# Parting the second half of w_in inside and right behind the last expert, with four banks for h in the last layer

**Profile.** The page is one execution under the profiler, slowest core; times in us unless marked ns, Lnnn a source line. Parts: engine busy times, 40 slices in busy tenths (PEclk is TensorE's granted clock), DMA queues, the critical chain, the costliest instruction groups (busy, mean ns, idle before and its releaser), DMA issues.

```text
span 785.2 us, 15875 instructions
## 1 busy us (share of the span) xinstructions
PE 750.1 (96%) x5503; PEld 701.6 (89%) x5503; DVE 666.6 (85%) x1683; ACT 501.0 (64%) x912; POOL 379.6 (48%) x548
## 2 busy tenths in 40 slices
PE   7899999999999999899999999999988999999997
PEld 5788898898888888799999999999977898898996
DVE  4999999999999999976676667676688999888885
ACT  6677776666677775475444444554578778677674
POOL 4656566545558785354000000001079978676774
PEclk9999999999999999989999999999999999999999
DMA  9930000800000303005566667587640002001001
GB/s 190 208 128 14 3 15 1 229 15 3 15 1 15 109 2 108 2 28 202 169 209 204 208 205 243 169 213 201 154 156 13 2 1 81 1 1 40 1 1 40
DMA packets 59853, 70.63 MB, mean 90 GB/s; under 512 B 21858, under 2 KB 39522, under 8 KB 59780
## 3 DMA queue, kind: packets, MB, share of 16 engines
q1 hardware_dynamic: 58340, 64.98, 29.2%
q0 software_dynamic: 1440, 4.72, 1.8%
HBM read 55.53 MB, written 14.16 MB: 89 GB/s over the span
## 4 chain that ended last, share of the span: by engine, by line
PE 56%; DVE 27%; issue 5%; POOL 5%; ACT 4%; DMA 2%; DVEq 0%; SPq 0%; ACTq 0%; POOLq 0%
PE bank L1711 15%; PE bank L1712 15%; PE bank L1713 15%; DVE best L879 9%; DVE pairs L881 6%; PE bank L1566 3%; DVE best L900 3%; DVE pairs L862 3%; DVE pairs L898 3%; PE bank L1542 2%; PE bank L1532 2%; DMA raw_last<-in_moe_w_in 1%; DVE joined L909 1%; DMA k_rows<-in_k 1%; PE bank L1516 1%
## 5 line engine op out<-in xcount | busy, mean ns | idle before, releaser
L1175 DVE RECIPROCAL r<-c 128x384 f32<-128x384 f32 x48 | 122.4, 2551 | 19.2 <-POOL c L815 18.6
L879 DVE MAX8 best<-pairs 128x8 f32<-128x288 f32 x288 | 116.7, 450 | 0.0
L1248 ACT ACTIVATE probsT<-bank 96x768 f32<-96x768 f32 x72 | 58.1, 807 | 90.4 <-PE bank L1549 88.0
L1566 PE MATMUL bank<-v_rows,probsT 96*128 96x65 f32 (+1 forms) x960 | 106.6, 264 | 2.6 <-ACT probsT L1248 2.5
L1566 PEld LDWEIGHTS bank<-v_rows,probsT 96*128 96x128 f32 (+1 forms) x960 | 102.8, 182 | 6.7 <-ACT probsT L1248 5.5
L881 DVE MATCH_REPLACE8 pairs<-best,pairs 128x288 f32<-128x288 f32 x216 | 95.5, 450 | 0.0
L1378 ACT ACTIVATE hTh<-bank 128x288 fp32r<-128x288 f32 x64 | 26.4, 413 | 103.7 <-PE bank L1713 101.9
L793 POOL DMA_INDIRECT x_rows_of_others<-slots_out,slot_index_of_others x3 | 3.9, 1304 | 181.1 <-DMA slots_out<-y_blocks 180.5
L685 POOL TENSOR_TENSOR pairs<-scores 128x288 int32<-128x288 int32 x72 | 57.7, 801 | 65.5 <-ACT scores L1234 65.1
L1067 DVE TENSOR_TENSOR wl<-raw,wh 128x1024 fp32r<-128x1024 f32 x60 | 73.1, 1218 | 18.0 <-ACT wh L1356 17.8
L815 POOL TENSOR_TENSOR c<-c,h 128x384 f32<-128x384 f32 x48 | 48.7, 1015 | 59.9 <-ACT h L1452 59.9
(11 more groups left out here) (183 smaller groups left out, 2249.8 us busy)
## 6 DMA issues: line engine op xcount, KB each, us to landing
raw<-in_moe_w SPq DMA_DIRECT2D x15, 2048.0 KB, 8.8
slots_in<-zeros SPq DMA_DIRECT2D x18, 256.0 KB
slot_rows<-slots_in SPq DMA_DIRECT2D x28, 144.0 KB, 8.8
slots_out<-y_blocks SPq DMA_DIRECT2D x28, 144.0 KB, 8.1
v_rows<-in_v SPq DMA_DIRECT2D x16, 144.0 KB, 4.7
out_rows<-out_rows SPq DMA_DIRECT2D x9, 256.0 KB, 2.4
q_rows<-in_q SPq DMA_DIRECT2D x8, 256.0 KB, 3.0
raw<-in_moe_w SPq DMA_DIRECT2D x4, 512.0 KB, 9.3
```

Source lines behind the costliest of these rows:

```text
L879: ins = nc.vector.max(best, cur)
L1175: nc.vector.reciprocal(rS[x][:], cS[x][:]).then_inc(s_d2, 1)
L1248: nc.scalar.activation(pT[x % 2][:], turned(x)[0:KP, 0:KJ * P], ACT.Exp, scale=SCALE).then_inc(s_ex, 1)
L1566: last = nc.tensor.matmul(dst[r_, :], pT[x % 2][:, j * P + r_.start:j * P + r_.stop], vn[:, bb * H + h, j, :], start=(j == 0), stop=(j == ...
```

**Starting point.**

- median time: 787.95 us
- profiled execution: 787.04 us, span 785.2 us, granted clock 0.992
- TensorE busy: 750.1 us (96%)
- VectorE busy: 666.6 us (85%)
- ScalarE busy: 501.0 us (64%)
- GpSimd busy: 379.6 us (48%)
- reciprocal of the last layer: 122.4 us, 48 of 2551 ns

**Reference program.**

```python
# mixture: N, D, E, F = 1152, 512, 8, 1024; capacity 288; expert_idx = argmax(x @ w_gate)
h = np.maximum(np.einsum('ecd,edf->ecf', disp, w1), 0.0)
y = np.einsum('ecf,efd->ecd', h, w2)
out[i] = gate_w[i] * y[expert_idx[i], pos[i]]      # for the tokens that are kept
# last layer: w_in is 512 x 2048, w_out 2048 x 512
h = x @ w_in
h2 = h * h
h3 = h2 * h
P = a[0] + a[1] * h + a[2] * h2 + a[3] * h3
Q = 1.0 + np.abs(b[0]) * np.abs(h) + np.abs(b[1]) * h2
g = P / (Q + 1e-06)
return g @ w_out
```

**Modification.** Half two of w_in is loaded into raw[0] during the last expert, as soon as the first half has been parted from it, and behind the store of expert 6's rows. Its pieces are cut by the columns f instead of by d, so that a piece can overwrite what the expert's later steps no longer read: two of them are parted at steps 6 and 7, one right behind the expert (its low part by GpSimd), one behind the rows of y. The pieces of the first halves move together to make room. The second half of w_out is loaded as before, but its pieces are parted at other steps. h of the last layer goes through a ring of four banks throughout (before: five, then three), and the transposes of x2 use one bank, at steps 6, 8, 10 and 12 instead of 10 to 13.

```diff
--- before.py
+++ after.py
@@ -143,11 +143,11 @@
         slot_col = at("slots_of_rows", o_a + 41472, [P, SB])
         idx_o = at("slot_index_of_others", o_a + 41536, [P, TG], U32)
         taken = at("token_of_slot", o_a + 18432, [KP, SB, GN], F32R)
-        yT = at("y_last_T", 2 * SLOT, [P, DC, CAP])
+        yT = at("y_last_T", o_a, [P, DC, CAP])
         yh = at("y_last_high", 3 * SLOT, [KP, SB, DM], F32R)
         yl = at("y_last_low", 3 * SLOT + SB * DM * 4, [KP, SB, DM], F32R)
         yf = at("y_last_rows", o_raw + 2 * RAW - SB * DM * 4, [KP, SB, DM])
-        raw_1 = [at(f"raw_last{i}", (2 + i) * SLOT + RAW, [P, W4]) for i in range(2)]
+        raw_1 = at("raw_last", 3 * SLOT + RAW, [P, W4])
         x2r = at("x2_rows", o_a + 24576, [P, TG, DM])
         orow = [at(f"out_rows{i}", o_a + 30720 + i * 2048, [P, DM]) for i in range(TG)]
         TB = GN * 4
@@ -274,8 +274,8 @@
         s_w2d = sem("w2_step")
         s_wh = sem("weights_high")
         s_wl = sem("weights_low")
-        s_tb = [sem(f"t_bank_filled{i}") for i in range(2)]
-        s_tf = [sem(f"t_bank_free{i}") for i in range(2)]
+        s_tb = sem("x2_turned")
+        s_tf = sem("x2_parted")
         s_xh = sem("xT_high")
         s_xl = sem("xT_low")
         s_xt = sem("xT_turned")
@@ -294,7 +294,7 @@
         s_yl = sem("y_last_low_made")
         s_yf = sem("y_last_rows_made")
         s_y7 = sem("y_last_out")
-        s_u1 = [sem(f"raw_last_in{i}") for i in range(2)]
+        s_u1 = sem("raw_last_in")
         s_wlp = sem("weights_low_by_pool")
         s_g2 = [sem(f"x2_rows_in{i}") for i in range(TG)]
         s_x2h = sem("x2T_high")
@@ -465,12 +465,8 @@
                 if 0 <= x < NH:
                     TK[x, st] = len(TK) + 1
 
-        def t_use(c):
-
-            return c % 2, c // 2
-
         G_AT = (1, 2, 3)
-        T_AT = (10, 11, 12, 13)
+        T_AT = (6, 8, 10, 12)
 
 
         Y_BANK = (6, 7, 0, 1)
@@ -480,21 +476,28 @@
             return b[0:KP, 0:SB * P].rearrange("m (k d) -> m k d", k=SB)
 
 
-        H2_FIRST = Y_BANK + (2,)
+        T_BANK = 6
 
         def h2_bank(m):
 
-            return bank(H2_FIRST[m % 5] if m < 10 else (m - 10) % 3)
+            return bank((2, 7, 0, 1)[m % 4] if m else T_BANK)
 
         def h2_steps_before(m):
 
-            return 0 if m < 5 else m - 4 if m < 10 else m - 2
-
-
-
-        HIGH_AT = {0: (0, 2), 2: (0, 3), 5: (1, 0), 6: (1, 1), 8: (1, 2), 10: (1, 3)}
-        LOW_BY_DVE = {1: (0, 2), 6: (1, 0), 9: (1, 2)}
-        LOW_BY_POOL = {3: (0, 3), 7: (1, 1), 11: (1, 3)}
+            return max(m - 3, 0) if m > 4 else 0
+
+
+
+
+        LAST_PIECES = {0: ((0, 0),), 1: ((0, 1), (0, 2)), 2: ((0, 3),), 3: ((1, 0), (1, 1)), 4: ((1, 2),), 5: ((1, 3),),
+                       6: ((2, 0),), 7: ((2, 1),)}
+        HIGH_AT = {4: 0, 6: 1, 8: 2, 10: 3}
+        LOW_BY_DVE = {7: 1, 12: 3}
+        LOW_BY_POOL = {5: 0, 9: 2}
+
+        def by_f(t, c):
+
+            return t.rearrange("p (d f) -> p d f", d=DC)[:, :, c * (F // NQ):(c + 1) * (F // NQ)]
 
 
 
@@ -506,7 +509,7 @@
 
         def x2_bank(g, d):
 
-            return bank(2 + d) if g == 0 else bank(6 + t_use(4 * g + d)[0])
+            return bank(2 + d) if g == 0 else bank(T_BANK)
 
         def x_step(first):
 
@@ -569,8 +572,8 @@
 
             def load_unit(e, which):
 
-                if isinstance(e, int) and (e == E or e == 0) and which == 0:
-                    load_in_blocks(raw[0], w_in[:, 0:F] if e else w1[0], s_raw[0])
+                if isinstance(e, int) and (e >= E or e == 0) and which == 0:
+                    load_in_blocks(raw[0], w_in[:, (e - E) * F:(e - E + 1) * F] if e else w1[0], s_raw[0])
                     return
                 if not isinstance(e, int):
                     src = (w1, w2)[which][bass.ds(e, 1)].rearrange("o (c p) f -> p (o c) f", p=P)
@@ -611,10 +614,11 @@
                     if not first:
                         sp.wait_ge(s_xt, e * DC)
                     load_rows(e + 1)
-                if not last:
-                    sp.wait_ge(s_wl, e * 8 + 4)
-                    load_unit(e + 2, 0)
-                if not first:
+                if last:
+                    store_rows(e - 1)
+                sp.wait_ge(s_wl, e * 8 + 4)
+                load_unit(e + 2, 0)
+                if not first and not last:
                     store_rows(e - 1)
                 if not last:
                     sp.wait_ge(s_wl, e * 8 + 8)
@@ -628,10 +632,8 @@
             for e in (E - 2, E - 1):
                 expert(e, False, e == E - 1)
 
-            sp.wait_ge(s_h, E * FC)
-            load_in_blocks(raw_1[0], w_in[:, F:2 * F], s_u1[0])
             sp.wait_ge(s_yp, DC)
-            sp.dma_start(raw_1[1][:].rearrange("p (c f) -> p c f", c=FC), wout_unit(1)).then_inc(s_u1[1], 16)
+            sp.dma_start(raw_1[:].rearrange("p (c f) -> p c f", c=FC), wout_unit(1)).then_inc(s_u1, 16)
             for i in range(TG):
                 sp.wait_ge(s_g1[i], 16)
             sp.wait_ge(s_yf, DC)
@@ -795,11 +797,15 @@
                     in_=ys[0:SLOTS - CAP + 1, :], in_offset=bass.IndirectOffsetOnAxis(ap=idx_o[:, t:t + 1], axis=0),
                     bounds_check=SLOTS - CAP, oob_is_err=False).then_inc(s_g1[t], 16)
 
-            def low_piece(which, c):
-
-                pool.wait_ge(s_wh, 8 * E + NQ * which + c + 1)
-                nc.gpsimd.tensor_tensor(piece(wl[2 + which], c), piece(raw_1[which], c), piece(wh[2 + which], c).bitcast(F32),
-                                        ALU.subtract).then_inc(s_wlp, 1)
+            pool.wait_ge(s_wh, 8 * E + 3)
+            nc.gpsimd.tensor_tensor(by_f(wl[2], 2), by_f(raw[0], 2), by_f(wh[2], 2).bitcast(F32), ALU.subtract
+                                    ).then_inc(s_wlp, 1)
+
+            def last_low_piece(c):
+
+                pool.wait_ge(s_wh, 8 * E + NQ + c + 1)
+                nc.gpsimd.tensor_tensor(piece(wl[3], c), piece(raw_1, c), piece(wh[3], c).bitcast(F32), ALU.subtract
+                                        ).then_inc(s_wlp, 1)
 
             def gather(t):
 
@@ -827,7 +833,7 @@
                 rational(m)
                 g, f = divmod(m, FC2)
                 if m in LOW_BY_POOL:
-                    low_piece(*LOW_BY_POOL[m])
+                    last_low_piece(LOW_BY_POOL[m])
                 if f in G_AT and g < NG - 1:
                     pool.wait_ge(s_y7, 16)
                     pool.wait_ge(s_x2l, 4 * g + 4)
@@ -1067,6 +1073,12 @@
                 nc.vector.tensor_tensor(piece(wl[slot], c), piece(raw[which], c), piece(wh[slot], c).bitcast(F32),
                                         ALU.subtract).then_inc(s_wl, 1)
 
+            def low_piece_by_f(n, c):
+
+                dve.wait_ge(s_wh, n + 1)
+                nc.vector.tensor_tensor(by_f(wl[2], c), by_f(raw[0], c), by_f(wh[2], c).bitcast(F32), ALU.subtract
+                                        ).then_inc(s_wl, 1)
+
             def low_piece_by_blocks(n, slot, c):
 
                 dve.wait_ge(s_wh, n + 1)
@@ -1120,12 +1132,18 @@
                                                    hTh[f % 2][:].bitcast(F32), ALU.max, ALU.subtract).then_inc(s_hl, 1)
                     if f == 0 and not first:
                         y_out(e - 1)
-                    if isinstance(e, int) and e == E - 2 and f >= NQ:
+                    if last:
+                        for w, c in LAST_PIECES[f]:
+                            if w < 2:
+                                low_piece(e * 8 + w * NQ + c, w, w, c)
+                            else:
+                                low_piece_by_f(e * 8 + w * NQ + c, c)
+                    elif isinstance(e, int) and e == E - 2 and f >= NQ:
                         low_piece_by_blocks(e * 8 + f, 3, f % NQ)
                     else:
                         low_piece(e * 8 + f, 2 * (1 - odd) + f // NQ, f // NQ, f % NQ)
-                    if last and f >= FC - SB:
-                        token_of_slot(f - FC + SB)
+                    if last and f in (2, 4, 5):
+                        token_of_slot((2, 4, 5).index(f))
                     d = f - x_step(first)
                     if 0 <= d + 1 < DC and not last:
                         x_turned(e + 1, d + 1)
@@ -1148,24 +1166,22 @@
                 nc.vector.tensor_tensor(yl[:, :, d_], rows_of(bank(Y_BANK[d])), yh[:, :, d_].bitcast(F32), ALU.subtract
                                         ).then_inc(s_yl, 1)
 
-            def last_low_piece(which, c):
-
-                dve.wait_ge(s_wh, 8 * E + NQ * which + c + 1)
-                nc.vector.tensor_tensor(piece(wl[2 + which], c), piece(raw_1[which], c), piece(wh[2 + which], c).bitcast(F32),
-                                        ALU.subtract).then_inc(s_wl, 1)
+            def last_low_piece(c):
+
+                dve.wait_ge(s_wh, 8 * E + NQ + c + 1)
+                nc.vector.tensor_tensor(piece(wl[3], c), piece(raw_1, c), piece(wh[3], c).bitcast(F32), ALU.subtract
+                                        ).then_inc(s_wl, 1)
```

(74 more changed lines are left out.)

**Effect.** Change in run time: -0.39%.

The changed kernel takes 784.92 us (median of 18 executions, 782.26 to 786.64) against 787.78 for the kernel before (18, 784.92 to 790.39) in the same sessions. The ratio is 0.9961 with a 95% interval of 0.9949 to 0.9972: 2.9 us faster.

What follows compares the result with a forecast made beforehand. TensorE bounds the kernel, losing about 8.2 us while the last layer's pipeline fills. 8.2 less 3.5 of waits left and 0.4 for a copy gives 4.3, about 4.1 after clock: 783.8 us, range 781.0 to 786.8.

Steps and rivals of the forecast that it cites:

- The forecast of 783.8 us: Whole changed kernel: about 4.1 us gained, time 783.8 us, range 781.0 to 786.8.
- The likelier outcome by the forecast: Whole kernel: faster than before by over 0.5%, given a chance of 0.52.
- the band beside it: Whole kernel: time within 0.5% of the kernel before, given a chance of 0.42.
- A ceiling of 8.2 us in the fill: Between 575 and 612 us TensorE does 28.8 us of work in 37, so at most about 8.2 us can be won.
- 3.5 of waits left: Start of the last layer: 3.5 us of TensorE waits stay after the change, subtracted from the 8.2 us lost.
- forecast 1.6: Start of the last layer: the first gl should come 1.6 us earlier, the piece between the first two h being gone.
- 1.35 us before the first out step: Start of the last layer: a TensorE wait of 1.35 us expected to stay before the first out step.
- 0.8 and 0.9 at later gl: Last layer's filling pipeline: two waits for later low parts of g, 0.8 and 0.9 us, expected to stay.
- 0.5 at the gathered rows of x2: Last layer: a wait of 0.5 us for the gathered rows, now turned at step 6 instead of 10.
- The ring of four banks brings nothing: Last layer: TensorE is full behind 612 us, so four banks for h in place of three should gain nothing there.
- The move into the last expert costs 0.4 us: Behind the last expert: ScalarE's copy puts yT off by 0.4 us; ACT and DVE otherwise have room in that expert.
- The strongest way to the other side: GpSimd's subtraction slows DVE's turning of y, and step 6's turn waits for gathers, 3 us or more: 788.5 us; slower 0.06.

**Why the prediction was right, and what it missed.**

Two stretches are told apart here: the passage, from the start of the last expert to the first matmul of the last layer, and the last layer, from that matmul to the end.

The main cause of the outcome: the parting of the second half of w_in has left the start of the last layer, which became 4.7 us shorter, and part of that was given back in the passage, because the second w_in lands after the last expert's step 6 asks for it. In the profiled executions the last layer took 217.67 us before and 212.98 after, the passage 34.35 and 37.99: 4.7 us won and 3.6 lost. The loss changes from execution to execution. In a second trace of the changed kernel the passage took 35.69 us (and the last layer 214.30), in one with the banks of before 35.91, in one with the second w_out parted later 35.15: 1.3, 1.6 and 0.8 us lost. The medians differ by 2.9 us (787.78 and 784.92), more than the first pair of traces.

**The forecast of 783.8 us.** 784.92 lies in the range of 781.0 to 786.8. The gain forecast was 4.1 us and the measured one 2.9. The likelier outcome by the forecast, faster by over 0.5% with a chance of 0.52, did not come; the ratio of 0.9961 lies inside the band beside it, with a chance of 0.42. There is luck in it: the cost of the passage was forecast far too small, and if every execution had lost and won what the profiled pair did, 1.05 us in all, the time would have been 786.7, at the edge of the range.

**A ceiling of 8.2 us in the fill, 3.5 of waits left.** The prediction counted 8.2 us lost while the pipeline of the last layer fills, waits and lower clock together, and 3.5 us of waits that stay. The difference, 4.7 us, is what the last layer won. The TensorE's waits in it fell from 6.5 us (2.91, 1.33 and 2.27) to 3.4 (1.07 and 2.35), and the kernel before had, behind its first and longest wait, a stretch at 1.2 GHz that the kernel after has not (windows of the kernel before: bounds and length, busy time and instructions of PE, PEld, DVE, ACT, POOL, then clock, DMA share, GB/s):

```profile
580.00:582.00 2.00, 0.97 (x3) 0.84 (x4) 1.97 (x4) 2.00 (x5) 2.00 (x3) 0.85 0.48 131
582.00:584.00 2.00, 2.00 (x6) 1.54 (x6) 2.00 (x2) 2.00 (x6) 1.84 (x2) 0.50 0.00 0
584.00:586.00 2.00, 2.00 (x11) 1.81 (x10) 2.00 (x1) 0.83 (x2) 1.98 (x3) 0.80 0.21 35
```

That is 2 us times (0.15 + 0.50 + 0.20) = 1.7 us; with the 6.5 us of waits it is the 8.2 of the ceiling, and with the 3.1 us of waits gone it makes 4.8. The first wait became 1.8 us shorter as the first low part of g (gl, made by GpSimd) comes earlier, forecast 1.6: it starts 10.60 us behind the first matmul instead of 12.43. These starts are read from the trace of each kernel:

```profile
581.62 1.01 POOL L827 TENSOR_TENSOR gl<-g,gh 128x384 fp32r<-128x384 f32 x1
```

in the kernel after, with its first matmul at 571.02, and 579.96 with 567.53 before. The second wait, 1.33 us, went with the pieces at the first steps. With a subtraction of one piece's size put back at GpSimd's step 3, a wait of 1.57 us stood there again and the last layer took 214.70 us, 1.7 more; with one put back at VectorE's step 1 it took 214.16, 1.2 more. Each was put back alone and ran shorter than the piece that had stood there (1.89 for 2.40 us, 1.66 for 2.36), so the two figures are no split of the 4.7 us. That the earlier first h shortens the first wait, and with it spares the lower clock, was not run by itself.

**Which waits are left.** The sum held and its parts did not. Forecast were 1.35 us before the first out step, 0.8 and 0.9 at later gl and 0.5 at the gathered rows of x2, which are now transposed from step 6 on instead of step 10. Found were 1.07 us before the first out step, none at the later gl, none for the gathered rows, and one of 2.35 at the transpose of step 8:

```profile
604.65 0.55 PE L1846 MATMUL bank<-ident,x_rows 128*128 128x128 f32 x3 [2.35 <-DVEq L1180]
```

There is one bank for the transposes now, so each waits until VectorE has parted the one before, and VectorE does that behind its own step. The prediction thought of this transposing only as waiting for its data.

**The ring of four banks brings nothing.** Right. The kernel before with the ring of four PSUM banks for h, and one bank for the transposes, took 787.75 us, ratio 0.9997 (0.9982 to 1.0012). The changed kernel with the banks of before took 784.79 with a last layer of 212.65 us. In the first, 2.3 us of waits for g became 2.4 at the transposes; in the second, 2.4 at the transposes became 1.9 for g.

**The move into the last expert costs 0.4 us.** This is the term that was wrong in size: the passage lost 3.6 us in the profiled execution and 0.8 to 1.6 in the three others with this load. The prediction reasoned that ScalarE and VectorE have room in the last expert, which is right, and charged 0.4 us for a copy behind the expert. With the second half of w_in fetched in two halves of columns, every piece stayed where it was and the passage took 34.36 us; even the 0.4 was not there. What the prediction put at nothing, without a reason, is the time at which the load lands. The chain of the kernel after, at the place:

```profile
545.52 12.60 DMA raw<-in_moe_w_in
558.14 1.07 ACT wh L1383
559.23 1.23 DVE wl L1079
560.46 0.38 DVE hTl L1131
560.88 0.40 PE bank L1738
```

The load can be issued only when the first half of w_in has been parted (544.19 us); step 6 is ready to copy at 554.8, and the last bytes land at 558.1. Behind the late copy VectorE subtracts the same piece (wl), the low part of the next h stands behind that in its queue (hTl), and the TensorE, which needs it, stops for 1.8 us. Then its clock, which had been 1.00 (2.4 GHz) up to that stop, falls to 1.2 GHz (windows of the kernel after, as above):

```profile
560.00:562.00 2.00, 1.12 (x8) 1.12 (x9) 1.97 (x4) 1.80 (x3) 0.53 (x1) 0.97 0.00 0
562.00:564.00 2.00, 2.00 (x11) 1.93 (x10) 0.90 (x2) 0.41 (x1) 2.00 (x1) 0.50 0.00 0
564.00:566.00 2.00, 2.00 (x14) 1.96 (x14) 0.73 (x2) 0.97 (x2) 0.18 (x1) 0.68 0.45 136
566.00:568.00 2.00, 2.00 (x16) 1.95 (x15) 1.20 (x3) 0.97 (x2) 0.00 (x0) 1.00 1.00 336
```

Lost by the lower clock are 2 us times (0.03 + 0.50 + 0.32) = 1.7 us; with the 1.8 us stop that is 3.5 of the 3.6. In the three other traces with this load the TensorE stopped for 0.6 to 1.3 us and its clock stayed up there. In the total time the remedy shows less clearly than in the traces: with the halves of columns 782.71 us against 783.54 for the changed kernel beside it, with ranges that overlap, and 781.01 against 783.20 where both have the second w_out parted later.

**Why the load is late.** Each of its four DMAs writes 32 partitions, and they move 203 to 256 GB/s with the DMA engines busy all the time. A plain load of the same 2 MB by one DMA to all 128 partitions, which leaves the rows in another order, moved 412 to 420 GB/s, landed 8.1 us after its issue, and gave a passage of 34.36 us. Holding back the gathers that run beside it (of the rows that other experts made) shortened the load by 0.4 to 1.5 us, so they are the smaller part. Whether it is the 32 partitions, the four DMAs or the order of the rows that halves the rate is not isolated by a run. In the kernel before, the same slow load was there and the pieces waited for it too, but behind the turning of the last expert's y, beside which the load could run.

**The strongest way to the other side.** The prediction named GpSimd's subtraction beside the turning of y, and the early transposes waiting for the gathers. The first costs nothing that shows (the passage is 34.36 us with it, where w_in is in time, and 34.35 without); the wait at the transposes was one for VectorE, not for the gathers. The way in which the time could have ended there, a late load, was not named. With a form of the load that kept only a quarter of the DMA engines busy (share 0.26) and landed after 27.7 us, the kernel took 798.32 us, so the danger was real.

**What beats both kernels.** The second w_in in two halves of columns and the second w_out parted two to three steps later: 781.01 us, ratio 0.9916 (0.9900 to 0.9931).

**What to carry to other kernels.**

When work is moved earlier, ask of its data what was asked of its engines: when can the load be issued, at what rate does this very access pattern move (read it from an earlier load of the same form in the trace), and what stands behind the first instruction that waits for it, in that engine's queue. If it is a close thing, split the load in the order in which its pieces are used. And sum a gain by stage: here a wait of 3.4 us on an engine that is 36% idle took back, in one execution, 3.6 of 4.7 us won elsewhere. Look at more than one trace before a size is believed: the same loss was 0.8 to 1.6 us in three others.

**What the runs showed of the hardware.**

- A load whose DMAs write 32 partitions each ran at 203 to 256 GB/s with a DMA share of 1.01 to 1.08, one over 128 partitions at 412 to 420 with 1.02 and 1.03: the share of busy time does not tell at what rate the engines move.
- With four blocks as the outermost dimension of the source, a DMA share of 0.26 and 105 GB/s: a load over all partitions took 27.7 us where the block-wise one took 12.8 to 13.9.
- A stop of the TensorE of 1.8 us was followed by 1.2 GHz for some 3.4 us, which cost 1.7 us (0.50 and 0.68 in two windows of 2 us). So were the longest stops of the kernel before (2.9 us) and of that kernel with the ring of four banks (3.2), and two stops of 2.3 us, in the second trace of the changed kernel and in the one with halves of columns. Stops of 2.3 to 2.7 us in other traces (2.35 in the first of the changed kernel) were not: the length of the stop alone does not decide.
- GpSimd's subtraction of 128x1024 took 1.89 to 3.38 us beside busy neighbours, VectorE's 1.22 in most places and 1.66, 1.85 and 2.36 us where GpSimd worked beside it.
